# Expert layers of a fused attention and mixture-of-experts kernel: from one 128-row tile at a time to units of two or three tiles

**Profile.** How to read it: one execution, slowest core, us unless ns; L and a number is a source line. 1 busy time by engine, 2 the same in 40 slices (tenths; PEclk the granted TensorE clock), 3 DMA queues, 4 the chain that set the end, 5 groups by cost and what they waited for, 6 DMA issues and landing times.

```text
span 752.0 us, 17132 instructions
## 1 busy us (share of the span) xinstructions
PE 706.1 (94%) x5222; PEld 634.9 (84%) x5223; DVE 467.8 (62%) x1129; ACT 354.3 (47%) x611; POOL 157.7 (21%) x182
## 2 busy tenths in 40 slices
PE   5999999999879999999999999997899999999992
PEld 4899899999768888888898888987688988888992
DVE  5887889886456667574757576754464553645520
ACT  3666657663144635443535464530554454545420
POOL 4222252533401121222122112212011111111101
PEclk9999999997699999999999999998999999999997
DMA  8477875754260625431515263301674564644110
GB/s 173 82 152 171 195 173 109 159 130 161 107 223 22 211 63 179 135 125 38 204 33 171 73 210 123 125 11 43 214 238 140 163 188 130 214 147 142 48 42 21
DMA packets 147115, 99.46 MB, mean 132 GB/s; under 512 B 110047, under 2 KB 137994, under 8 KB 147072
## 3 DMA queue, kind: packets, MB, share of 16 engines
q1 hardware_dynamic: 140608, 86.19, 40.9%
q0 software_dynamic: 6464, 12.72, 4.7%
HBM read 83.00 MB, written 23.14 MB: 141 GB/s over the span
## 4 chain that ended last, share of the span: by engine, by line
PE 68%; DMA 11%; issue 8%; DVE 5%; ACT 3%; SPq 2%; ACTq 1%; POOL 1%; POOLq 0%; DVEq 0%
DMA out<-send_row,out_idx 7%; PE banks_y L897 7%; PE banks_y L899 7%; PE banks_y L898 7%; PE bank_a L887 6%; PE bank_a L889 6%; PE bank_a L888 6%; PE banks_y L771 5%; PE bank_b L906 5%; PE banks_s L750 3%; PE banks_y L763 2%; DMA raw_q<-in_q 2%; PE banks_y L701 2%; PE banks_s L962 1%; PE banks_y L922 1%
## 5 line engine op out<-in xcount | busy, mean ns | idle before, releaser
L897 PE MATMUL banks_y<-w_hi,h_hi 128*128 128x384 f32 x384 | 133.9, 349 | 1.4 <-DVE h_lo L1547 1.4
L899 PE MATMUL banks_y<-w_hi,h_lo 128*128 128x384 f32 x384 | 129.5, 337 | 0.0
L898 PE MATMUL banks_y<-w_lo,h_hi 128*128 128x384 f32 x384 | 129.3, 337 | 0.0
L887 PE MATMUL bank_a<-w_hi,x_hi 128*128 128x512 f32 x288 | 125.7, 436 | 3.2 <-DVE x_lo L1541 3.2
L1243 DVE TENSOR_TENSOR w_lo<-raw_w,w_hi 128x768 fp32r<-128x768 f32 x128 | 116.5, 952 | 10.9 <-DMA sorted_rows<-rows,slot_idx 5.6
L889 PE MATMUL bank_a<-w_hi,x_lo 128*128 128x512 f32 x288 | 114.9, 399 | 0.0
L888 PE MATMUL bank_a<-w_lo,x_hi 128*128 128x512 f32 x288 | 114.9, 399 | 0.0
L1137 ACT ACTIVATE h_hi<-bank_b 128x512 fp32r<-128x512 f32 x96 | 57.4, 598 | 101.4 <-PE bank_b L906 101.4
L1007 ACT ACTIVATE w_hi<-raw_w 128x768 fp32r<-128x768 f32 x128 | 101.0, 840 | 0.0
L1547 DVE TENSOR_TENSOR h_lo<-bank_b,h_hi 128x512 fp32r<-128x512 f32 x96 | 66.1, 689 | 55.7 <-ACT h_hi L1137 55.5
L1133 ACT ACTIVATE hid<-bank_a 128x512 f32<-128x512 f32 x96 | 57.2, 596 | 70.2 <-PE bank_a L889 70.2
(11 more groups left out here) (187 smaller groups left out, 1098.4 us busy)
## 6 DMA issues: line engine op xcount, KB each, us to landing
raw_w<-in_moe_w SPq DMA_DIRECT2D x29, 1536.0 KB, 7.5
xs<-sorted_rows SPq DMA_DIRECT2D x48, 194.0 KB, 6.1
raw_f<-in_f_logit SPq DMA_DIRECT2D x32, 144.0 KB, 3.3
raw_k<-in_k SPq DMA_DIRECT2D x32, 144.0 KB, 3.0
raw_q<-in_q SPq DMA_DIRECT2D x32, 144.0 KB, 3.5
raw_v<-in_v SPq DMA_DIRECT2D x32, 144.0 KB, 2.8
kept<-sorted_rows SPq DMA_DIRECT2D x21, 194.0 KB, 2.3
sorted_rows<-pad_row SPq DMA_DIRECT2D x16, 194.0 KB, 2.3
```

Source lines behind the costliest of these rows:

```text
L887: pe.matmul(ps_h[half], x_hi[:, kd, :], hi, start=(kd == 0), stop=False)
L897: pe.matmul(ps_out, h_hi[:, kf, :], hi, start=(kf == 0), stop=False)
L898: pe.matmul(ps_out, h_hi[:, kf, :], lo, start=False, stop=False)
L899: ins = pe.matmul(ps_out, h_lo[:, kf, :], hi, start=False, stop=(kf == KF - 1))
```

**Timings so far.**

- measured time, median: 752.38 us
- profiled execution, its own time / span: 753.76 us / 752.0 us
- mean granted TensorE clock: 0.969
- PE busy: 706.1 us (94%)
- DVE / ACT / POOL busy: 467.8 / 354.3 / 157.7 us
- PE share of the chain that ended last: 68%
- tile loads (`xs<-sorted_rows`): 48, of which the layer B stores to `out` count 21
- transposes of the hidden tile (L906): 384, 59.6 us busy
- first / last transpose of an input tile (L962): 212.4 / 724.4 us

**Computes.**

```python
def _moe_ref(x, expert_emb, tau, w1, w2):            # layer A, every row
    expert_idx = np.argmax(xn @ en.T / tau, axis=1)  # xn, en: normalised rows
    gate_w = softmax(logits)[np.arange(N), expert_idx]
    for e in range(E):
        mask = expert_idx == e
        h = np.maximum(x[mask] @ w1[e], 0.0)
        out[mask] = gate_w[mask, None] * (h @ w2[e])

def _moe2_ref(x, w_skip, w_gate, w1, w2):            # layer B, on layer A's output
    do_compute = (x @ w_skip) > 0
    out = x.copy()                                   # the other rows pass through
    ...                                              # routing by xc @ w_gate
        h = np.maximum(xc[mask] @ w1[e], 0.0)
        y[mask] = gate_w[mask, None] * (h @ w2[e])
    out[do_compute] = xc + y
```

**Modification.** Experts are walked in units of two tiles, with one unit of three tiles first where the number of tiles is odd (every expert has at least two). W1 blocks of 128 x 128 are now the stationary operand and the split tokens of the whole unit (256 or 384 columns) are streamed, so the hidden layer comes out already transposed: ReLU and the high part are one ScalarE instruction, the low part one VectorE instruction, per block of 128 hidden features, in a ring of three PSUM banks. The transposes of the hidden tile are gone. The second product is as before, tile by tile; that of the last tile of a unit is done after the next unit's inputs are transposed. Routing for layer B works on three slots at once, and the sends go slot by slot. The second read of each tile is gone: rows stay in SBUF (`xs[0]`, `xs[1]`, `xs_rest`). One raw weight buffer is left: W1 of the next expert is loaded when W1 of this one is split, W2 likewise, and W2 of an expert is split in the expert's own first unit instead of one expert ahead. The idle matmuls ahead of each layer are fewer and in part placed after the plan.

```diff
-        raw_w0 = sb("raw_w0", [P, SLICES, SW])
+        raw_w = sb("raw_w", [P, SLICES, SW])
-        ps_h = [bank_a[:, 0:HALF], bank_a[:, HALF:F]]
-        ps_ht = [bank_b[:, 0:HALF], bank_b[:, HALF:F]]
+        ps_h = [bank_a[:, 0:512], bank_a[:, 512:1024], bank_b[:, 0:512]]
...
+        def over_units(engine, m, unit, expert=None):
+            engine.wait_ge(plan_ready[m], 1)
+            with engine.Fori(0, E // 2) as e2:
+                for par in range(2):
+                    e = 2 * e2 + par
+                    n, rest_before, u0 = units_of(engine, m, e)
+                    if expert is not None:
+                        expert(par, e, u0, n)
+                    odd = n & 1
+                    with engine.If(odd > 0):
+                        unit(par, e, u0, 3, 0, rest_before)
+                        settle(engine)
+                    with engine.If((n >> 1) > odd):
+                        with engine.Fori(odd, n >> 1) as j:
+                            unit(par, e, u0 + j, 2, j, rest_before)
+                            settle(engine)
...
-                        pe.matmul(ps_h[half], x_hi[:, kd, :], hi, start=(kd == 0), stop=False)
-                        pe.matmul(ps_h[half], x_hi[:, kd, :], lo, start=False, stop=False)
-                        ins = pe.matmul(ps_h[half], x_lo[:, kd, :], hi, start=False, stop=(kd == KD - 1))
+                def expand(par, size, kf, s=s):
+                    cols = columns(size)
+                    bank = ps_h[kf % 3][:, cols]
+                    for kd in range(KD):
+                        hi, lo = w1_block(w_hi[par][:], kd, kf), w1_block(w_lo[par][:], kd, kf)
+                        pe.matmul(bank, hi, x_hi[:, kd, cols], start=(kd == 0), stop=False)
+                        pe.matmul(bank, hi, x_lo[:, kd, cols], start=False, stop=False)
+                        ins = pe.matmul(bank, lo, x_hi[:, kd, cols], start=False, stop=(kd == KD - 1))
+                    ins.then_inc(s["h"], 1)
...
-                def hidden_t(half, t, s=s, freed=None):
-                    pe.wait_ge(s[f"relu{half}"], t + 1)
-                    for j in range(KF // 2):
-                        ins = pe.transpose(ps_ht[half][:, j * P:(j + 1) * P],
-                                           hid[:, half * HALF + j * P:half * HALF + (j + 1) * P], ident[:])
...
+                    by_rows(pe, par, size, j, take_first)
+                    pe.wait_ge(s["row"], 3 * u + 2)
+                    if size == 3:
+                        take(size, 0, xs[par])
+                    if m == 0:
+                        pe.wait_ge(g["slot"], u + 1)
+                        route_t(1)
...
+                    in_first(pe, size, j, old_expert)
+                    if size == 2:
+                        settle(pe)
+                        with pe.If(j > 0):
+                            old_product(par)
+                    if m == 0:
+                        route_logit(1, 3 * u + 2)
+                    wait_split(pe, we, 1)
+                    pe.wait_ge(s["x_lo"], 3 * u + 3)
+                    r = route_at(size)
+                    for kf in range(KF):
+                        if kf >= 3:
+                            pe.wait_ge(s["h_lo"], KF * u + kf - 2)
+                        expand(par, size, kf)
...
+                    wait_split(pe, we, 2)
+                    pe.wait_ge(s["row"], 3 * u + 3)
+                    for slot in range(SLOTS - size, 2):
+                        for kf in range(KF):
...
+                            ins = contract(par, slot, (kf,))
...
+                def hidden_high(size, kf, u, s=s):
+                    act.wait_ge(s["h"], KF * u + kf + 1)
+                    act.activation(h_hi[:, kf, columns(size)], ps_h[kf % 3][:, columns(size)], ACT.Relu).then_inc(s["h_hi"], 1)
...
+                def hidden_low(size, kf, u, s=s):
+                    dve.wait_ge(s["h_hi"], KF * u + kf + 1)
+                    dve.scalar_tensor_tensor(out=h_lo[:, kf, columns(size)], in0=ps_h[kf % 3][:, columns(size)], scalar=0.0,
+                                             in1=h_hi[:, kf, columns(size)].bitcast(F32), op0=ALU.max,
+                                             op1=ALU.subtract).then_inc(s["h_lo"], 1)
...
-            keep_warm(bank_a, 200)
+            JUNK_A, JUNK_B = (6, 4), (9, 8)
+            keep_warm(bank_a, JUNK_A[0])
...
-                    keep_warm(bank_b, 110)
+                    keep_warm(bank_a, JUNK_A[1])
```

More of the change, by code:

```diff
@@ L65, in gla_moe_program @@
     WELEM = KD * F
-    MAX_TILES = N // P + E
+    MAX_UNITS = (N // P + E) // 2 + 1
+    SLOTS = 3
+    T = SLOTS * P
     SLICES = 8
@@ L271, in in_range, with units_of @@
             return nc.s_assert_within(value, low, high, skip_runtime_bounds_check_because="made so by make_plan")
-        def over_tiles(engine, m, tile):
+        def units_of(engine, m, e):
+            both = engine.value_load(plan[m][0:1, 2, bass.ds(e, 1)], min_val=2, max_val=PACK * MAX_UNITS + N // P)
+            rest_before = both >> PACK_BITS
+            return in_range(both & (PACK - 1), 2, N // P), rest_before, rest_before + e
+        def over_units(engine, m, unit, expert=None):
             engine.wait_ge(plan_ready[m], 1)
@@ new lines, in by_rows, with unless_last_expert @@
+        def by_rows(engine, par, size, j, body):
+            if size == 3:
+                body(xs[par])
+            else:
+                settle(engine)
+                with engine.If(j < 1):
+                    body(xs[par])
+                    settle(engine)
+                with engine.If(j > 0):
+                    body(xs_rest)
+                    settle(engine)
+        def unless_last_expert(engine, m, par, e, body):
+            if m == 1 and par == 1:
+                settle(engine)
+                with engine.If(e < E - 1):
+                    body()
+                    settle(engine)
+            else:
+                body()
@@ L294, in if_unsafe, with took, done, columns @@
+        def took(size, slot):
+            return 2 if size == 2 and slot == 2 else 1
+        def done(size, slot):
+            return 2 if size == 2 and slot == 1 else 1
+        SLOT_ORDER = {2: (1, 2), 3: (1, 2, 0)}
+        X_COUNT = {1: 1, 2: 2, 0: 3}
+        def columns(size):
+            return slice((SLOTS - size) * P, T)
+        def route_at(size):
+            return 3 - size
         def if_unsafe(engine, body):
@@ L349, in x_part_before @@
             return x_part(g - 1) if g > 0 else None
-        HI_PAIRS = (8, 9, 10, 11, 12, 13, 14, 14)
+        HI_PAIRS = (8, 9, 10, 11)
         W_PAIRS = range(4, 9)
[L354 to L361, removed]
         @block.sync
@@ L387, in load_gates, with load_w1, load_w2, load_next @@
                     sp.dma_start(gate_w_t[:, kd, E:E + 1], w_skip[kd * P:(kd + 1) * P, :]).then_inc(gate_in, 16)
[L389 to L401, removed]
+            def load_w1(m, e):
+                sp.dma_start(raw_w[:, 0:SLICES // 2, :].rearrange("p a x -> p (a x)").rearrange("p (k f) -> p k f", k=KD),
+                             weights[m][0][bass.ds(e, 1)].rearrange("o p k f -> (o p) k f")).then_inc(w1_in, 16)
+            def load_w2(m, e):
+                sp.dma_start(raw_w[:, SLICES // 2:SLICES, :].rearrange("p a x -> p (a x)").rearrange("p (k d) -> p k d", k=KF),
+                             weights[m][1][bass.ds(e, 1)].rearrange("o p k d -> (o p) k d")).then_inc(w2_in, 16)
+            def load_next(m, e, par, load):
+                if par == 0:
+                    return load(m, within(e + 1, 1, E - 1))
+                with sp.If(e < E - 1):
+                    load(m, within(e + 1, 1, E - 1))
                 if m == 0:
-                    with sp.If(e > E - 3):
-                        load(1, within(e - (E - 2), 0, 1), par)
+                    with sp.If(e > E - 2):
+                        load(1, 0)
             def load_first_expert(piece):
@@ new lines, in rows_at, with load_first @@
+                def rows_at(first_row, size, m=m):
+                    return sorted_rows[m][bass.ds(first_row, size * P), :].rearrange("(c p) x -> p c x", p=P)
+                def load_first(e, n, dst, m=m, f=f):
+                    odd = n & 1
+                    with sp.If(odd > 0):
+                        sp.dma_start(dst[:, 0:3, :], rows_at(e * REG, 3)).then_inc(f["xs_first"], 16)
+                    with sp.If(odd < 1):
+                        sp.dma_start(dst[:, 1:3, :], rows_at(e * REG, 2)).then_inc(f["xs_first"], 16)
@@ new lines, in load_rest, with expert @@
+                def load_rest(e, n, j, m=m, f=f):
+                    sp.dma_start(xs_rest[:, 1:3, :], rows_at(e * REG + j * (2 * P) + (n & 1) * P, 2)).then_inc(f["xs_rest"], 16)
+                sp.sem_inc(f["xs_rest"], 16)
+                def expert(par, e, u0, n, m=m, f=f):
+                    we = e + m * E
+                    if par == 0:
+                        with sp.If(e < 1):
+                            if m == 0:
```

(251 more changed lines are left out.)

565 lines of the change are left out of this document (189 added, 376 removed).

**Estimate beforehand.** It took TensorE, busy 94% of the span in both expert layers, as setting the pace. Its terms summed as 752 - 46 - 5 - 3 + 7 + 13 + 5 = 723 us, rounded to 720 for small waits, range 700 to 746.

**Outcome.** The edit cost 7.6% of the run time.

The changed kernel takes 810.64 us (median of 10 runs, 806.38 to 814.95); the kernel before takes 752.73 us in the same comparison. The ratio is 1.0764, with a 95% interval of 1.0727 to 1.0802: slower by about 58 us.

The account below looks back on a forecast made before the run.

Parts of the forecast that it names:

- The failed step: Both expert layers: at about 22 units TensorE waits for the just-finished product's row, and weight splits precede hidden blocks; 13 us added.
- The forecast's strongest way to slower: W1 products: weight load does not fit under 256 columns, pace 0.17 us, 63 us more, about 780 us; slower had chance 0.10.
- the estimate of 0.1 us for a weight load: W1 products: a weight load costs 0.1 us, just under the 0.12 us that 256 columns take.
- Removed transposes: Expert layers: 8 hidden transposes and the slow first matmul behind them go in each of 48 tiles; 46 us saved.
- the price of shorter streams: W1 products: 0.01 us added for each of 36 matmuls on some 25 tiles; 7 us added.
- The passage between the layers: Before layer B: the first tile's 8.1 us wait for rows behind weight loads shrinks, those weights already being in; 5 us saved.
- The end of the attention: End of the attention: splitting W2 later relieves it; 3 us saved.
- minimum of two: Expert layers: an expert with one tile now computes two, half such a tile counted; 5 us added.
- small waits of before: Last step of the sum: some small waits of the kernel before go too, taking 723 to 720 us.

**Why the prediction was wrong.**

The forecast was 720 us (700 to 746). Measured were 810.64 us: slower, where a gain was forecast.

**The main cause.** In layer A the finished rows are sent from the same buffer into which the next products are written. A unit's six sends can be issued only when its routing is done, near the unit's end. They are issued mostly 1.3 us apart by GpSimd, and the next row may be written only when they have landed. TensorE needs that row at the start of the next unit and stood still for it twelve times, up to 7.8 us, 59.9 us in all. The kernel before copied each row to a send buffer first and had 3.0 us of such waits. With that copy alone put back, the changed kernel took 744.1 us instead of 810.6, and its waits for the row were 3.1 us; the kernel before took 753.7 us beside it. With three sends a unit instead of six, and no copy, it took 767.8 us.

**Where the 64.6 us of layer A come from.** TensorE's idle time grew by 61.3 us (from 5.6 to 66.9 us). The instructions themselves, 1837 in both, took 297.6 us in the changed kernel and 276.6 us with the send buffer back: 20.9 us more, at a granted clock of 0.89 against 0.99. Ten of the standstills are longer than 4 us, and at each of them the granted clock is at its lower level, 1.2 GHz, for 3 to 10 us (0.50 of full speed over the 3.7 us behind one of 7.03 us). Some 2.7 of the 20.9 us have another start: the first 27 instructions of layer A took 6.6 us at a clock of 0.54, behind a wait of 2.8 us for the layer's first rows, and 3.9 us at full clock with the send buffer back, where that wait was 1.3 us. Against this the work is 17.6 us less than before (276.6 against 294.3). 61.3 + 20.9 - 17.6 = 64.6 us.

**The failed step** is the term "at each of about 22 units TensorE waits for the row of the product it has just finished ... 0.6 us each, 13 us". It took the wait as the time in which VectorE makes the row, and did not follow what VectorE itself waits for before it writes: the count of sends that have landed. The changed kernel's program shows it: `send_row` is gone, the row's write stands behind `slot_free`, and GpSimd raises that only behind the sends.

```python
                for k in SEND_ORDER:                            # GpSimd, behind a unit's sends
                    pool.wait_ge(row_sent[k], 16 * units)
                    pool.wait_ge(row_direct[k], 16 * units)
                    pool.sem_inc(slot_free[0][k], 1)
...
                dve.wait_ge(slot_free[0][slot], sends)          # VectorE, ahead of the write of row_out
```

In the trace before, behind layer A, one send's landing stood on the chain for 3.51 us, and that was a hint. The wait measured in layer A alone was 59.9 us, not a share of 13. The units were 19, 11 of them in layer A.

**The forecast's strongest way to slower was the wrong one.** It was that a weight block does not load under 256 streamed columns, so that the pace is 0.17 us. Measured at full clock: 0.12 us from start to start, as the forecast's sum had it. That agrees with the estimate of 0.1 us for a weight load, which was taken from gate products with 9 columns (0.097 us each).

**The gain was sized well.** Removed transposes less the price of shorter streams were put at 46 - 7 = 39 us. With the send buffer back, TensorE's busy time in the two layers is 17.6 + 16.9 = 34.5 us below that of before. The price is a slip: 0.01 us for 36 matmuls on 25 tiles is 9 us and not 7. But only 18 of the 48 tiles ran in units of two, with 256 columns, which makes 6.5 us by the same rate.

**The terms beside it.** The passage between the layers was to give 5 us; it got 2.3 us longer. The 8.1 us load read there in the kernel before was that of the second tile: it was issued at 528.38, when the first transposes had begun (527.22), and TensorE, at work on the first tile, waited 0.42 us for it.

```profile
536.52 0.55 PE L962 MATMUL banks_s<-ident,xs 128*128 128x128 f32 x3 [0.42 <-DMA xs<-sorted_rows]
```

The end of the attention was to give 3 us; its stretch was 215.5 us after and 212.4 before, with 212.0 to 214.6 in three variants of the changed kernel, so nothing is shown there. No tile was added by the minimum of two (48 input tiles before and after; 5 us were put in for it). With the send buffer back the small waits at unit starts still cost: idle time is 12.9 us above that of before in layer A and 6.1 us in layer B, 19 us where 13 us were put in.

**Why even that kernel ends at 744 us.** In its trace the whole is 11.4 us below before: 34.5 us less busy time in the layers, 19.0 us more idle time in them, 2.7 us more in the passage and 1.4 us more in the attention. The forecast had 32 us less. So the waits alone do not explain the distance. The gain came out 4.5 us smaller than forecast, the waits 6 us larger, the passage 7.7 and the attention 4.4 us worse; 3 us of "small waits of before" were counted off without a source, and the 5 us for added tiles were not needed.

**Open.** In layer B of the changed kernel TensorE is idle for 5.3 us ahead of the first W1 product, and for 5.5 to 6.0 us in the three variants of it that were run. The trace names VectorE's weight split as the releaser, but the program doesn't wait for that slice there: the W1 slices it needs were split by 536, and `x_lo` was ready at 599.2, 4.1 us before the start at 603.2. Between 599 and 603.5 the two DMA queues that carry instructions move three packets, and none in the 3 us before and the 6 us behind; so a load of instructions may be what TensorE waited for. That is not shown, and nothing was tried there.

**What to carry to other kernels.**

When a change removes a copy, ask what the copy let go of: who reads the buffer, when the last reader can even start, and who must write it next. Follow each write of the pacing engine's input back through every semaphore, across slow engines and DMA landings. If a buffer is released late in one unit and needed early in the next, a term for it has to be the whole chain of sends and not the time of the write. Grouping tiles makes such a chain longer: here six sends at once instead of two, also for a unit of two tiles, whose third slot is empty.

**What the runs showed of the hardware.**

- Sends with indices issued by GpSimd came mostly 1.3 us apart (0.98 us of it busy) and landed in 2.0 us at best, 2.6 us in the median to the sorted rows. The Trainium skill, page "DMA: Bandwidth & Descriptors", section "Anatomy of one DMA — SWDGE (gpsimd) path", gives about 2.0 us of fixed cost per such transfer, most of it the confirmation of the write, and on top the bytes at 436 GB/s. For the 199 KB of a full slot of sorted rows that makes 2.5 us, an estimate from that page's figures, and the median of 2.6 us agrees. Two sends in the chain behind a standstill landed in 2.08 and 2.11 us; they go to the output and move only the rows that skip layer B. The 1.3 us from issue to issue is a cost of its own: with six in a row it counted for more than the landing.
- A pause of TensorE can cost more than its length. In layer A 48.4 us of extra idle time came with 20.9 us of extra busy time for the same instructions. Each of the ten waits of more than 4 us had a stretch at the lower clock with it. With the send buffer back there were six pauses of 1.1 to 1.9 us, and only behind two of them (1.3 and 1.9 us) did the clock fall. The Trainium skill, page "TensorE: Matmul & The Clock Gate", section "HAM oscillation — how this bites in real kernels", describes a kernel that pays the lower clock again at every block because it pauses for data between blocks; the clock of 0.50 behind the 7.03 us pause and 0.99 over layer A once the long pauses were gone agree with it, though the wait here is for a buffer to write to and not for data.
- 128 x 128 float32r weight blocks, a new one for each matmul, loaded under 256 streamed columns at a pace of 0.12 us and under 384 columns at 0.17 to 0.18 us.
